# Input conversions of the next block moved three to four tiles later in a fused convolution and two-layer MLP kernel

### What is the reference?

```python
# x: 2 x 4096 x 192, weight_gen: 2 x 4096 x 8 x 7, all float32
w = softmax(weight_gen, axis=-1)                       # 7 causal taps for each token and head
x_unf = x_pad[:, idx, :].reshape(B, S, K, H, group)    # 6 zero rows ahead of each sequence
x = einsum('bshk,bskhg->bshg', w, x_unf).reshape(8192, 192)
g = x @ w_gate                                         # 192 x 1536
x = (g * sigmoid(g) * (x @ w_val)) @ w_out             # 1536 x 192
h = x @ moe2_w_in                                      # 192 x 2048
out = (h * clip(h + 3, 0, 6) / 6) @ moe2_w_out         # 2048 x 192
```

### Which lines change?

Three things move. On ScalarE, the main high part goes from the place of tile 11 to that of tile 12 (behind the activation of tile 12 and the rounding of tile 11), and the two halves of the tail's high part go to tiles 13 and 14. On VectorE, the three low parts go from the slots (11, 1), (12, 0), (12, 1) to the slots (14, 1), (15, 1), (16, 1). TensorE's stream and all waits stay as they are. Period 0 has no plain tiles, and converts the input of block 1 behind its loop, as before.

```diff
@@ ScalarE, period(i)
-                    if n == N1 - 1 and has_next and not fixed(i, 0):
+                    if n == N1 and has_next:
                         input1_hi(i + 1)
-                        input1_tail_hi(i + 1, 0)
-                        input1_tail_hi(i + 1, 1)
+                    if n in (N1 + 1, N1 + 2) and has_next:
+                        input1_tail_hi(i + 1, n - N1 - 1)
@@ VectorE, between(i, n, slot)
-                elif (n, slot) in ((N1 - 1, 1), (N1, 0), (N1, 1)) and has_next and not fixed(i, 0):
-                    input1_lo(i + 1, 2 * (n - N1 + 1) + slot - 1)
+                elif n in (N1 + 2, N1 + 3, N1 + 4) and slot == 1 and has_next:
+                    input1_lo(i + 1, n - N1 - 2)
```

### Where does the old version spend its time?

The page is one execution under the profiler, slowest core; times in us unless marked ns, Lnnn a source line. Parts: engine busy times, 40 slices in busy tenths (PEclk is TensorE's granted clock), DMA queues, the critical chain, the costliest instruction groups (busy, mean ns, idle before and its releaser), DMA issues.

```text
span 1249.3 us, 26501 instructions
## 1 busy us (share of the span) xinstructions
PE 1211.2 (97%) x10696; PEld 1040.0 (83%) x10696; DVE 880.2 (70%) x1353; ACT 651.0 (52%) x1178; POOL 57.1 (5%) x43
## 2 busy tenths in 40 slices
PE   5679999999999999999999999999999999999998
PEld 5458998989889898888989888898888889898876
DVE  7588677686867768686686867768686776864554
ACT  1554654545455464645546454554645555454554
POOL 5450200000000000000000000000000000000000
PEclk9899999999999999999999999999999999999999
DMA  5240101010010100001010000101001010000000
GB/s 166 83 116 5 34 1 45 2 46 1 1 45 2 45 1 22 25 1 45 1 46 1 14 33 1 46 1 45 1 2 45 1 45 2 14 1 1 14 13 14
DMA packets 11766, 32.00 MB, mean 26 GB/s; under 512 B 1048, under 2 KB 5784, under 8 KB 11544
## 3 DMA queue, kind: packets, MB, share of 16 engines
q1 hardware_dynamic: 11672, 30.53, 7.6%
HBM read 24.24 MB, written 6.29 MB: 24 GB/s over the span
## 4 chain that ended last, share of the span: by engine, by line
PE 94%; DVE 2%; ACT 2%; DMA 1%; issue 1%; POOL 0%; SPq 0%; ACTq 0%; POOLq 0%
PE up_bank L806 34%; PE acc L821 24%; PE up_bank L812 17%; PE acc L828 15%; PE up_bank L1203 1%; DMA stage<-in_moe_w_gate_dram 1%; DMA stage<-in_moe_w_val_dram 1%; DVE hid_lo L684 1%; PE acc L1104 0%; PE acc L1117 0%; DVE prod_even L571 0%; PE acc L1136 0%; ACT hidden L431 0%; DVE hidden L676 0%; POOL up_lo L382 0%
## 5 line engine op out<-in xcount | busy, mean ns | idle before, releaser
L806 PE MATMUL up_bank<-in_hi,up_hi 64*128 64x512 f32 x1280 | 355.0, 398 | 18.0 <-DVE hidden L676 12.4
L806 PE MATMUL up_bank<-in_hi,up_lo 64*128 64x512 f32 x1280 | 348.5, 388 | 0.0
L806 PE MATMUL up_bank<-in_lo,up_hi 64*128 64x512 f32 x1280 | 348.3, 388 | 0.0
L821 PE MATMUL acc<-hid_hi,dn_hi 64*128 64x512 f32 x872 | 337.6, 387 | 0.0
L828 PE MATMUL acc<-hid_hi,dn_tail 64*128 64x512 f32 x872 | 337.5, 387 | 0.1
L821 PE MATMUL acc<-hid_lo,dn_hi 64*128 64x512 f32 x872 | 337.2, 387 | 0.0
L821 PE MATMUL acc<-hid_hi,dn_lo 64*128 64x512 f32 x872 | 336.9, 386 | 0.0
L828 PE MATMUL acc<-hid_lo,dn_tail 64*128 64x512 f32 x872 | 336.8, 386 | 0.0
L679 DVE SCALAR_TENSOR_TENSOR hidden<-hidden,up_bank 128x512 f32<-128x512 f32 x256 | 175.9, 687 | 196.7 <-ACT hidden L433 196.2
L684 DVE TENSOR_TENSOR hid_lo<-hidden,hid_hi 128x512 fp32r<-128x512 f32 x448 | 312.5, 697 | 1.2
L433 ACT ACTIVATE hidden<-up_bank,half_col 128x512 f32<-128x512 f32 x256 | 176.4, 689 | 226.1 <-DVE hid_lo L684 213.5
(11 more groups left out here) (88 smaller groups left out, 1468.3 us busy)
## 6 DMA issues: line engine op xcount, KB each, us to landing
window<-in_x_dram SPq DMA_DIRECT2D x14, 960.0 KB
out_dram<-out_rows SPq DMA_DIRECT2D x16, 384.0 KB, 2.3
stage<-in_moe_w_out_dram SPq DMA_DIRECT2D x7, 384.0 KB, 3.5
window<-in_x_dram SPq DMA_DIRECT2D x4, 472.5 KB
taps<-in_weight_gen_dram SPq DMA_DIRECT2D x1, 1568.0 KB, 13.6
stage<-in_moe_w_in_dram SPq DMA_DIRECT2D x4, 256.0 KB, 2.7
stage<-in_moe_w_gate_dram SPq DMA_DIRECT2D x3, 256.0 KB, 2.8
stage<-in_moe_w_val_dram SPq DMA_DIRECT2D x3, 256.0 KB, 8.3
```

The source lines that it names most:

```text
L806: return nc.tensor.matmul(dst[:, :], w[lane[half], col:col + P], a[lane[half], :], start=first and product == 0, stop=False)
L821: return nc.tensor.matmul(acc[y][0], w[lane[half], k, :], a[lane[half], n % RING, :], start=half == LOW and product == 0 and k == 0, stop= ...
```

### How long did it take before?

| what | value |
|---|---|
| median of 3 runs | 1250.46 us (1250.44 to 1251.09) |
| the profiled execution's own time | 1251.09 us |
| its span in the trace | 1249.3 us |
| TensorE matmul busy | 1211.2 us, 97% of the span |
| VectorE busy | 880.2 us, 70% |
| ScalarE busy | 651.0 us, 52% |
| mean granted TensorE clock | 0.997 |
| chain that ended last | TensorE 94%, VectorE 2%, ScalarE 2%, DMA 1% |

### What was predicted before the run?

The prediction took TensorE to bound the kernel where the change acts, busy without a gap at full clock. It added 14 waits of 3.0 us, 42 us, to 1250.5 us: 1292.5 us, range 1281 to 1301 us.

### What happened to the run time?

Run time went up by 5.3%.

| | before | after |
|---|---|---|
| median | 1250.45 us (1249.25 to 1251.09, 4 runs) | 1316.78 us (1315.01 to 1317.67, 4 runs) |
| ratio to before | 1 | 1.053 (95% interval 1.0512 to 1.0549) |
| span of the profiled execution | 1249.3 us | 1315.7 us |
| TensorE matmul busy | 1211.2 us | 1233.1 us |
| mean granted TensorE clock | 0.997 | 0.978 |

The change costs 66.3 us. The forecast was a loss of 42 us, in a range that ended at 1301 us. In the profiled executions TensorE's idle time (span less busy time) rose by 44.5 us, from 38.1 to 82.6 us, and its busy time by 21.9 us, with as many matmuls as before.

The account below looks back on a forecast made before the run.

Parts of the forecast that it names:

- The wait, its place and its length: At tile 12's first down product: TensorE idles until the last low conversion ends near 661.4, against 658.44 before; 3.0 us.
- The start of the chain: Tile 16's activation starts near 658.6, right behind tile 16's last low-half up product, which ends at 658.61.
- The placement as the cause: Last low conversion on VectorE, behind tile 16's product and tile 15's low part, makes TensorE wait 3.0 us.
- The count, 14 times 3.0 = 42 us: The 3.0 us wait occurs once in each of periods 1 to 14, adding 42 us; no other gaps return it.
- Nothing to gain at tile 11: Old place of the conversions: TensorE is busy without a gap, so freeing ScalarE and VectorE removes almost nothing.
- the 1 or 2 us that the forecast thought might come back: Waits of the first periods, shortened by tile 13's earlier activation, may return 1 or 2 us.
- The step that failed: the sum: Whole kernel: 1250.5 us plus 42 us of waits gives 1292.5 us.
- a slower restart: At the stall: a shorter chain, or one lengthened by semaphores and slower restart, moves it between 2.2 and 3.6 us.

### Why the prediction had the cause right and the time wrong

The change makes the kernel 66.3 us slower (1250.45 to 1316.78 us). The main cause is one placement: the last low conversion of the next block's input stands on VectorE behind the product of tile 16. That product depends on an up product that TensorE has only just finished, and TensorE's very next instruction, the first down product of tile 12, overwrites the banks that the conversion reads. So TensorE stands idle for 3.09 us in each of 14 periods, 43.3 us in all. Nearly all of the other 23.0 us are a consequence: behind each wait TensorE ran for 3.4 us at the lower level of its clock, with matmuls of 0.62 us where they take 0.39 us, and its busy time grew by 21.9 us.

- **The wait, its place and its length: right.** Forecast were 3.0 us, built from the activation, the product, the low part of tile 15 and the conversion in series; measured were 3.09 us, in the forecast order. The agreement is a little closer than the working: the 3.0 us were counted from the old start of the down product, and counted from the end of the up product, as the idle time is, the forecast's own terms give 2.8 us (658.61 to 661.4). Measured were 0.72 us from activation to product, 0.61 us to the low part, 0.72 us to the conversion, 0.87 us for it, and 0.14 us until TensorE resumed, which the sum did not have.
- **The start of the chain: right, but no reason was given.** The forecast let the activation of tile 16 start right behind the up product, though in the trace of the kernel before it started 0.79 us behind it. It came true (0.03 us) because the conversions of tiles 11 and 12 had moved away too: with the last conversion moved alone it started 0.69 us behind.
- **The placement as the cause: right.** With the last conversion moved alone the kernel took 1330.07 us, so this placement is enough for the whole loss and more. With the second low conversion one slot and the third two slots earlier, so that the last no longer stands behind the product of tile 16, the waits were 1.7 us and the kernel took 1274.55 us. With the low parts one tile later than in the kernel before, ending 2.5 us before TensorE needs them, it took 1249.69 us against 1249.49 us: VectorE's parts that come later but in time cost nothing.
- **The count, 14 times 3.0 = 42 us: right.** The trace has 14 waits and 43.3 us.
- **Nothing to gain at tile 11: right.** TensorE's idle time ahead of its up products was 18.0 us before and 19.4 us after, so the 1 or 2 us that the forecast thought might come back did not. Clearing that place was of use to ScalarE and VectorE alone: with their old work left there and only the last part moved, they reached tile 16 later and the waits were 3.76 us.
- **The step that failed: the sum.** It priced the wait as idle time only, and let semaphores and "a slower restart" stretch the stall to 3.6 us at most. The term left out is the clock after the gap: 23.0 / 14 = 1.6 us each time, more than half of the wait again, so a period lost 4.81 us. With the gap filled by matmuls whose results nobody uses, the wait for the conversion stayed, the mean clock returned from 0.978 to 0.997, and the kernel took 1294.31 us, where the forecast had 1292.5 us for the wait alone. The range, up to 1301 us, held the sum without this term and could not hold it with it.
- **Could it have been seen ahead?** Yes, in the trace of the kernel before. Its steady periods show no low clock, as TensorE had no gap there, but its start does: TensorE waited 2.95 us for VectorE, and 1.3 us after it had resumed the clock fell to 0.50 for 3.4 us, with matmuls of 0.62 us. (Timeline, then window, of the kernel before.)

```profile
54.89 0.50 PE L806 MATMUL up_bank<-in_hi,up_hi 64*128 64x512 f32 x2 [2.95 <-DVE hidden L676]
...
58.25 0.62 PE L812 MATMUL up_bank<-in_tail_lo,up_tail_hi 64*128 64x512 f32 x1
```

```profile
56.18:59.60 3.42, 3.42 (x20) 2.61 (x16) 0.71 (x2) 3.39 (x4) 0.00 (x0) 0.50 0.14 38
```

Half speed over 3.4 us costs 1.7 us. In each of 14 periods that is 24 us, an estimate from these rows, and with it the forecast's 1292.5 us becomes 1316 us. The rows are no proof for a steady period, since TensorE had shorter waits near this one, but they give the term a price, and the range should have held it. The Trainium skill, TensorE: Matmul & The Clock Gate, section "HAM oscillation — how this bites in real kernels", describes a kernel whose waits for data lower the clock in each turn of its loop, so that the work behind each wait starts slow. By that rule, the traces agree: a clock of 0.50 for 3.41 us behind a wait of 3.09 us, in each of the 14 periods. The section states its rule of thumb for idle gaps somewhat longer than the one here, while the waits of its example begin at about this length; for this gap the measurement decides.

The kernel with the last conversion alone moved lost 27.2 us beside its waits (79.8 - 52.6), and not 23.0 us. Its trace shows the same cause in another amount: behind three of its 14 waits the clock stayed low for 6.83 us and not 3.41 us. By half of the low stretches that is 29.0 us against 23.9 us, as an estimate. In these three the clock had fallen 0.8 us before TensorE resumed, in the eleven others at most 0.4 us before or only afterwards. Why that makes the stretch twice as long was not tested.

### What carries over to other kernels?

Before moving work that releases a buffer, find the instruction that takes the buffer next and what that engine does just ahead of it: if the moved work stands in its stream behind something that depends on that last piece, the whole chain is exposed however idle the engines look. When such a wait falls on TensorE, price it as idle time and, where it is as long as here, a second time as a stretch of half-speed matmuls behind it. Waits of like length anywhere in the old trace, its start too, tell whether the second price is due: look at the granted clock of the windows behind them.

### What did the runs show of the hardware?

The loss was not in proportion to the wait. Behind waits of 1.7 us the granted clock stayed at 1.00 and the kernel lost 24.3 us, no more than the 23.7 us of waits; behind waits of 3.09 us it fell to 0.50 for 3.41 us each time and the kernel lost 66.3 us, with 43.3 us of waits. Behind waits of 3.74 to 3.93 us it stayed low for 3.41 us in eleven periods and for 6.83 us in three, and the kernel lost 79.8 us, with 52.6 us of waits. A gap of 3.09 us that held 24 matmuls, with 0.38 us left idle, left the clock at 1.00. The price need not show within the gap itself: in the wait shown the clock read 1.00 for its 3.09 us, and 0.50 from 0.3 us after TensorE had resumed.
